# First head's mask ahead of the third leaky output, GpSimd's weight splits at other steps, and the second g difference two places ahead

**Profile.** One profiled execution on the slowest core, in us unless ns is written; L12 is line 12 of the kernel. 1 busy time (PEld: TensorE's weight loads), 2 busy tenths in 40 slices (PEclk: granted clock), 3 DMA queues, 4 the chain that ended last, 5 costly groups with the idle time before them and its releaser, 6 DMA issues.

```text
span 1129.0 us, 18280 instructions
## 1 busy us (share of the span) xinstructions
PE 1110.6 (98%) x6167; PEld 1016.7 (90%) x6167; DVE 858.5 (76%) x1192; ACT 597.7 (53%) x1266; POOL 600.3 (53%) x489
## 2 busy tenths in 40 slices
PE   8899999999999999999999999999999999999998
PEld 7799999999999999999999998888888888888886
DVE  7788587787787787885875526569877888897688
ACT  6686576575675665674753325424434344245330
POOL 5696566675675676775755424236423354334232
PEclk9899999999999999999999999999999999999999
DMA  9342244443543554532426027666687656667445
GB/s 271 129 149 63 89 169 155 162 160 127 177 167 128 199 160 150 189 130 89 152 82 251 2 78 267 192 199 191 192 280 258 199 188 196 195 215 245 156 155 181
DMA packets 84875, 190.06 MB, mean 168 GB/s; under 512 B 5952, under 2 KB 11072, under 8 KB 84800
## 3 DMA queue, kind: packets, MB, share of 16 engines
q1 hardware_dynamic: 67648, 151.29, 41.1%
q10 hardware_dynamic: 17152, 37.75, 9.7%
HBM read 147.07 MB, written 41.94 MB: 167 GB/s over the span
## 4 chain that ended last, share of the span: by engine, by line
PE 88%; DVE 5%; ACT 3%; issue 2%; DMA 1%; DVEq 0%; SPq 0%; ACTq 0%
PE p_y L1293 7%; PE p_h L1271 7%; PE p_y L1294 7%; PE p_y L1295 7%; PE p_h L1272 7%; PE p_h L1273 7%; PE p_y L1303 6%; PE p_y L1304 6%; PE p_y L1305 6%; PE p_pair L1303 3%; PE p_h L1303 3%; PE p_pair L1304 3%; PE p_h L1304 3%; PE p_pair L1305 3%; PE p_h L1305 3%
## 5 line engine op out<-in xcount | busy, mean ns | idle before, releaser
L580 POOL TENSOR_TENSOR gs_lo<-hidden,gs_hi 128x1024 fp32r<-128x1024 f32 x60 | 154.5, 2579 | 273.8 <-ACT gs_hi L796 273.8
L497 POOL TENSOR_TENSOR g_lo<-g_raw,g_hi 128x384 fp32r<-128x384 f32 x112 | 120.5, 1076 | 176.4 <-ACT g_hi L670 176.4
L1293 PE MATMUL p_y<-g_hi,w_hi 128*128 128x384 f32 x512 | 176.9, 346 | 0.9 <-DVE g_lo L931 0.8
L1271 PE MATMUL p_h<-x_hi,w_hi 128*128 128x384 f32 x504 | 173.4, 344 | 0.0
L1294 PE MATMUL p_y<-g_lo,w_hi 128*128 128x384 f32 x512 | 172.1, 336 | 0.0
L1295 PE MATMUL p_y<-g_hi,w_lo 128*128 128x384 f32 x512 | 172.0, 336 | 0.0
L1272 PE MATMUL p_h<-x_lo,w_hi 128*128 128x384 f32 x504 | 168.9, 335 | 0.0
L1273 PE MATMUL p_h<-x_hi,w_lo 128*128 128x384 f32 x504 | 168.9, 335 | 0.0
L670 ACT ACTIVATE g_hi<-g_raw 128x384 fp32r<-128x384 f32 x128 | 67.3, 526 | 177.5 <-DVE g_raw L926 173.8
L791 ACT ACTIVATE hidden<-hidden 128x1024 f32<-128x1024 f32 x48 | 50.9, 1061 | 153.0 <-DVE hidden L1024 153.0
L1303 PE MATMUL p_y<-gs_hi,down_ring 128*128 128x512 f32 x336 | 130.9, 390 | 0.6 <-DVE bottom L1064 0.6
(11 more groups left out here) (159 smaller groups left out, 2656.8 us busy)
## 6 DMA issues: line engine op xcount, KB each, us to landing
up_ring<-pairs SPq DMA_DIRECT2D x84, 512.0 KB, 4.3
down_ring<-pairs SPq DMA_DIRECT2D x84, 512.0 KB, 4.3
pairs<-pair_split ACTq DMA_DIRECT2D x16, 1024.0 KB, 5.0
qkv_raw<-qkv SPq DMA_DIRECT2D x28, 576.0 KB, 3.7
qkv_other<-qkv SPq DMA_DIRECT2D x28, 576.0 KB, 3.7
pairs<-pair_split ACTq DMA_DIRECT2D x16, 768.0 KB, 3.7
w_ring<-weights SPq DMA_DIRECT2D x16, 512.0 KB, 5.4
w_raw<-halves ACTq DMA_DIRECT2D x16, 512.0 KB, 5.8
```

The source lines that it names most:

```text
L497: pool.tensor_tensor(g_lo[:, f % GRING, :], g_raw[:, f % 2, :], g_hi[:, f % GRING, :], ALU.subtract).then_inc(g_lo_done, 1)
L580: pool.tensor_tensor(gs_lo[:, j], source, gs_hi[:, j], ALU.subtract).then_inc(gs_lo_pool, 1)
L1271: pe.matmul(o, w_hi[:, f, cols], x_hi[:, c, :], start=(c == 0), stop=False)
L1293: pe.matmul(o, w_hi[:, f, cols], g_hi[:, s, :], start=(f == 0), stop=False)
```

**Old kernel.**

| | before |
|---|---|
| median of 3 (lowest, highest) | 1130.12 us (1129.44, 1130.18) |
| profiled execution, its own time | 1130.68 us |
| its span | 1129.0 us |
| TensorE busy | 1110.6 us (98%) |
| VectorE busy | 858.5 us (76%) |
| GpSimd busy | 600.3 us (53%) |
| ScalarE busy | 597.7 us (53%) |
| TensorE's share of the chain that ended last | 88% |
| granted TensorE clock, mean | 0.996 |

**Computes.**

```python
scores = scale * q_c @ k_full.T;  a = softmax(scores);  out_c = a @ v_full
x = out.transpose(0, 2, 1, 3).reshape(3072, 512)
h = x @ w_in                                     # 512 -> 2048
x = (max(h, 0) + alpha * min(h, 0)) @ w_out      # 2048 -> 512
h = x @ w2_in
y = (h * sigmoid(1.702 * h)) @ w2_out
```

**Modification.** In tile 0 GpSimd's splits of weight blocks 6 and 8 go to step 1 (from 2) and step 5 (from 4); ScalarE's split of block 8 goes from step 3 to 4. The first head of tile 0 is masked at step 2, ahead of leaky output 2 (before: step 3, behind leaky output 3), and its exponentials come at step 2 (before 3). In the last period the difference c21 is made behind "down" 4 (before 6), the split of g_mix behind "down" 5 (before 4), that of g_sum behind the first product of the last pass (before behind "down" 5), and the mix (6, 3) follows product 5 (before 3).

```diff
 def weights_at(i):
-    return 2 * i - 12 if i >= len(EARLY_AT) else {5: 0, 6: 2, 7: 3}[i]
+    return {5: 0, 6: 1, 7: 3, 8: 5}[i] if i <= len(EARLY_AT) else 2 * i - 12
...
         def first_mask(step):
-            return [h for h, s in enumerate(SCORES_AT) if s + (h < 2) == step]
+            return [h for h, s in enumerate(SCORES_AT) if s + (h == 1) == step and h]
         def exps_at(step, first):
-            return [h for h, s in enumerate(SCORES_AT) if s + (2 if first and h == 1 else 1) == step]
+            return [h for h, s in enumerate(SCORES_AT) if s + ([0, 2][h] if first and h < 2 else 1) == step]
...
+                    if first and k == SCORES_AT[0]:
+                        mask_scores(g0, 1, scores, p_score)
                     if kind == "up":
                         leaky(FB * t + f, f, first)
...
                         if n == PERIODS - 1 and j == 4:
+                            difference21(n)
+                        if n == PERIODS - 1 and j == 5:
                             split_gs(2, g_mix[:, :, :], n)
-                        if n == PERIODS - 1 and j == 5:
-                            split_gs(3, g_sum[:, :, :], n)
-                        if n == PERIODS - 1 and j == 6:
-                            difference21(n)
+                        if m == PERIODS - 1 and j == 0:
+                            split_gs(3, g_sum[:, :, :], m)
...
                         if m == PERIODS - 1 and j == 3:
                             mix(SPANS - 1, 4, 3)
+                        if m == PERIODS - 1 and j == 5:
                             mix(SPANS - 1, 6, 3)
```

**Outcome.** New time over old: 0.9984, so close to no change.

The changed kernel took 1127.97 us (median of 20; 1127.33 to 1129.76) where the kernel before took 1129.65 us in the same runs (median of 20; 1129.04 to 1131.08). The ratio is 0.9984, 95% interval [0.9977, 0.9991]: about 1.7 us, or 0.16%, faster. The profiled execution took 1128.59 us, its span is 1127.0 us (before 1129.0). Busy times hardly moved: TensorE 1109.9 us, VectorE 858.0, ScalarE 598.2, GpSimd 602.0.

What follows compares the result with a forecast made beforehand. TensorE (98% busy) was taken to bound the kernel. Terms of 0.4 + 2.0 + 0.8 = 3.2 us, with 0.3 lost again to VectorE's slack in the first tile, gave 1127.2 us, range 1125.6 to 1129.5.

Steps and rivals of the forecast that it cites:

- faster by over 0.2%: Whole kernel: time falls by more than 0.2%; chance 0.56.
- within 0.2%: Whole kernel: time stays within 0.2% of before; chance 0.38.
- 0.4 less 0.3: First tile: 0.4 us gained as VectorE's idle time before row_total shrinks, less 0.3 lost to VectorE's slack.
- The transposes 0.4 us sooner, as VectorE's idle 0.78 us goes: First tile: earlier exponentials remove VectorE's 0.78 us idle before row_total; GpSimd's second-head split takes back about half; 0.4 us gained.
- this collision: First tile: GpSimd's split of the second head, released at 47.2, runs beside VectorE's operations, taking back about half of 0.78 us.
- TensorE's waits only cut in two: First tile, before the first head's transposes: nearly the same idle time, in pieces of about 1.5 and 2.4 us.
- The clock stays up, 6 in 10, worth 2.0 us: First tile, behind the stall: with the stall cut in two TensorE's clock stays up, 6 in 10; 2.0 us gained.
- The end 0.8 us sooner, as GpSimd's splits leave the mix: Last period: GpSimd's splits end by about 1110.7, meeting a VectorE split, not the mix; last add about 0.8 us sooner.

**Why the prediction held in its range and missed in its terms.**

The kernel took 1127.97 us, 0.16% less than before; forecast was 1127.2 us in a range of 1125.6 to 1129.5, and "faster by over 0.2%" (0.56) was held likelier than "within 0.2%" (0.38), which came. The main cause of the measured gain is the end of the kernel: with the last period's part of the change alone it took 1.0 us less (1128.86 us against 1129.87), and the stretch from VectorE's last g_sum (the first combination of gated blocks that it forms in the last period) to the end of the last add is 30.7 us in all four traces with the old last period and 29.7 in all three with the new one. What was taken away there is one of VectorE's mixes of the totals, an addition of two tensors in SBUF, standing beside GpSimd's splits: the mix fell from 3.40 to 1.22 us. The first tile's part alone gave 0.4 us (1129.46 against 1129.87, an interval that holds zero).

That the time fell inside the range is in part luck. The largest term, 2.0 us for the clock, did not come. Without it the prediction had about 1129.1 us (its own terms give 1129.2, 0.9 under 1130.12); the kernel gained 1.7 us instead. Alone, the end gave 1.0 us where 0.8 stood in the sum, and the first tile 0.4 where 0.1 was left of it (0.4 less 0.3). And the kernel before took 1129.65 us in the later runs, 0.5 less than the 1130.12 that the forecast started from.

- **The transposes 0.4 us sooner, as VectorE's idle 0.78 us goes.** The idle time went, but from the first head's scores to its transposes it was 10.8 us, before 10.9: 0.1 us. VectorE's split of the second head's queries rose from 0.90 to 1.53 us beside GpSimd's split of the same head's keys, released by the same ScalarE operation. The prediction named this collision and took it at half of the 0.78 us; it took back nearly all. The Trainium skill ("SBUF — State Buffer", SBUF: two separate sides) says that a VectorE operation with two SBUF inputs and a GpSimd operation that reads SBUF share a port pair, which the one that starts first holds for its whole instruction. The trace agrees: this split takes 0.56 us at its shortest in the kernel, and here it started 0.3 us behind GpSimd's and ended 0.4 us behind the end of it.
- **TensorE's waits only cut in two.** Right: 1.37 and 2.54 us for one of 3.89 us, where about 1.5 and 2.4 were forecast.
- **The clock stays up, 6 in 10, worth 2.0 us.** This step failed, and in two ways. The granted clock was 0.50 from 50 to 56 us; before it was 0.50 from 50 to 54 and 0.67 in the next 2 us, and both traces have 6.8 us at half clock in all. TensorE's two down chunks (1.3 us of matmuls between the waits) didn't hold it, and not in this trace alone: the mean granted clock was 0.996 to 0.998 in all 20 runs, as before, and 0.999 or 1.000 in all 11 runs with the wait filled. And it wasn't worth 2.0 us: with the wait filled by twelve spare matmuls the clock stayed at 1.00 and TensorE was 1.9 us further on at the third head, but the kernel gained only about 0.9 us over the change (2.6 us against 1.7 under before). Of the 1.9 us 0.4 went into longer waits for VectorE, GpSimd and ScalarE behind that point (3.3 us against 2.9); where the rest went is not shown.
- **The end 0.8 us sooner, as GpSimd's splits leave the mix.** Right in mechanism and nearly in size: 1.0 us. The mix fell from 3.40 to 1.22 us, TensorE's wait of 0.62 us went, and the four adds that stood together at the end became two. With the difference and the two splits reordered alone, and the mix of the last pass left where it was, the kernel took 0.8 us less (1129.30 against 1130.08, an interval of the ratio that reaches just past 1) and the stretch was 30.0 us, with a new wait of TensorE of 0.89 us for VectorE, whose split of g_sum then stood ahead of the first product's adds.
- **What the prediction left out.** It put the weight blocks' move at nothing: no term of its sum has it. It is what makes the mask bearable: with mask and exponentials ahead alone the kernel was 2.1 us slower (1132.01 against 1129.87), as GpSimd idled 5.06 us, then did three weight blocks, and had the third head's low parts at 61.42 us; TensorE waited 1.78 us for them, and its clock fell a second time behind that wait, for 3.4 us more at half. With block 6 moved into that idle time and block 8 behind the third head, GpSimd began that head's keys at 52.2 us instead of 57.5 us before. The blocks' move alone gave 0.45 us (1129.63 against 1130.08, an interval that holds zero) and the whole first tile 0.4 us, so the mask ahead adds nothing that the medians can show. Single traces with an equally long slow stretch point the other way (80.9 us from the first scores to the first copy as before, 80.9 with the blocks alone, 80.5 with both), so how these tenths divide stays open.

The two parts alone add up to 1.4 us and the whole to 1.7 us (interval 1.0 to 2.6 us). With intervals of about 1 us on each side, how much of the first tile's 0.4 us is real stays open.

**What to carry to other kernels.**

When an operation moves ahead in one engine's list, follow the next consumer on every other engine whose input it delays: here VectorE's mask went ahead, so ScalarE split the second head later, so GpSimd stood idle and did the third head late, and the kernel was 2.1 us slower. Look for operations of VectorE and GpSimd that one event releases together: here a VectorE split released so took 1.53 us instead of 0.90, while VectorE's adds from PSUM kept their 0.6 to 0.7 us beside GpSimd. Idle time cut in pieces is not idle time removed, and time won on TensorE behind a stall is worth only what the other engines let through (1.9 us there, 0.9 in the kernel).

**What the runs showed of the hardware.**

- The length of the slow stretch behind the same stall is a matter of the run. With the same first tile, the granted clock was at half for 6.8 us in one trace and 3.4 us in another, and the distance from the first scores to the first copy was 81.6 and 80.5 us. With the first tile wholly as before it was 6.8 us twice and 3.4 us once, and the distance 81.8, 81.8 and 80.9 us. The execution times don't follow: the changed kernel's runs with a mean granted clock of 0.996 (six) and 0.998 (eleven) have the same median, 1127.93 us; why, stays open. The Trainium skill ("TensorE: Matmul & The Clock Gate", What's actually happening) says that the number of slow matmuls at a kernel's start varies from run to run; the traces show the like behind a stall.
- TensorE's clock fell behind a stall of 3.89 us and just so behind two of 1.37 and 2.54 us with 1.3 us of matmuls between them (6.8 us at half clock in both traces). With 2.24 us of matmuls in the second stall, which left 0.49 us of it, the clock stayed at 1.00.
- A VectorE operation with two SBUF inputs that started while GpSimd's split of 128x1024 ran ended about 1.1 us behind the end of that split. In the kernel before, the mix started at 1111.86 us and ended at 1115.26, GpSimd at 1114.19; in the kernel after, VectorE's split of g_sum started at 1108.60 us and ended at 1110.80, GpSimd at 1109.71. VectorE's adds that read a bank of PSUM kept 0.6 to 0.7 us each beside GpSimd's split.
- The delay goes both ways, and GpSimd doesn't keep its turn over several operations: in the kernel after, three of its splits in a row took 9.13 us, two of them 3.4 us and the last 2.4, which is what one takes alone. The first of the long ones started 0.06 us behind VectorE's second difference, the second while VectorE's split of g_mix, which had come first, was still running. VectorE's split of g_sum came while the third was running and had to wait for its end.
